# Hash products in 64-row tiles, the exponential's bias from the minimum, and experts in pairs

## The diff under test

The hash product of four 128x32 tiles becomes eight of 64x32: each takes 64 rows of the doubled q or k and 192 positions, and the two row halves write to two banks of PSUM, one of them the bank of the attention output. So the hashes wait for that output's scaling, and their waits stand ahead of the block's last transpose. The bias is computed from the minimum alone. VectorE fetches the half tile of block 4 too. For the second head GpSimd scales the bits before it makes the low part of q. The experts run in pairs (two turns together), and the last slot is filled in two halves, the first one after six of the twelve tiles of the slot sums.

```diff
-        hash_ps = ps[:, 7, 0:HC]
+        hash_ps = ps[:, 6:8, 0:HC // 2]
...
-        LATE = (0, 2)
+        LATE = (0, 2, 4)
...
         def fill(eng, n):
             s = slot_of(n)
-            if n < WIN0:
+            if n == SLOTS - 1:
+                for y in range(2):
+                    eng.wait_ge((half_summed, slot_sums)[y], 1)
+                    eng.dma_start(w2_sb(n // 2)[:, 4 * y:4 * y + 4, :], w2_d[n // 2][:, 4 * y:4 * y + 4, :])\
+                        .then_inc((half_got, w_got[s])[y], DMA)
+            elif n < WIN0:
...
-            low_q(1, 1, both_second)
             pool.wait_ge(k_low, 2)
             scale_bits(1)
+            pool.wait_ge(bits_scaled, 1)
+            low_q(1, 1, both_second)
...
             def hashes(src):
                 for j in range(NQ):
-                    last = nc.tensor.matmul(hash_ps[j * QUAD:(j + 1) * QUAD, :], proj_w,
-                                            src[:, j % 2, (j // 2) * HC:(j // 2 + 1) * HC], start=True, stop=True)
+                    for y in range(2):
+                        rows = slice(y * D, (y + 1) * D)
+                        first = (j // 2) * HC + y * (HC // 2)
+                        last = nc.tensor.matmul(hash_ps[j * QUAD:(j + 1) * QUAD, y, :], proj_w[rows, :],
+                                                src[rows, j % 2, first:first + HC // 2], start=True, stop=True)
                 last.then_inc(hash_ready, 1)
...
                     for j in range(HALF):
                         kt = b * HALF + j
+                        if kt == TILES - 1:
+                            meanwhile()
...
-                    transpose_probs(m, p)
+                    hashing = p == TILES - 2 and within(m, 2)
+
+                    def hashes_can_run():
+                        if hashing:
+                            pe.wait_ge(qk_in[r], (k + 2) * 2 * DMA)
+                            pe.wait_ge(hash_taken, m + 2)
+                            if within(m, -1):
+                                pe.wait_ge(x_scaled, m)
+
+                    transpose_probs(m, p, hashes_can_run)
...
-                    if p == TILES - 2 and within(m, 2):
-                        pe.wait_ge(qk_in[r], (k + 2) * 2 * DMA)
-                        pe.wait_ge(hash_taken, m + 2)
+                    if hashing:
                         hashes(both)
-                    if p == TILES - 1 and within(m, -1):
+                    if p == TILES - 1 and within(m, -1) and not within(m, 2):
                         pe.wait_ge(x_scaled, m)
...
             expert_turn(0)
-            for e in range(E):
+            expert_turn(1)
+            for e in range(0, E, 2):
+                for x in (e, e + 1):
+                    if x + 2 < E:
+                        expert_up(x + 2)
+                    expert_down(x)
                 if e + 2 < E:
-                    expert_up(e + 2)
-                if e + 1 < E:
-                    expert_turn(e + 1)
-                expert_down(e)
-                if e == 1:
+                    expert_turn(e + 2)
+                    expert_turn(e + 3)
+                if e == 0:
                     turn_c(0)
...
                 dve.wait_ge(min_found, g + 1)
+                nc.vector.tensor_scalar(exp_bias[:, r, p:p + 1], low, EMPTY, low, ALU.is_lt, ALU.mult)
                 nc.vector.tensor_scalar(exp_scale[:, r, p:p + 1], low, EMPTY, -1.0, ALU.is_lt, ALU.mult)\
-                    .then_inc(scale_found, 1)
-                dve.wait_ge(scale_found, g + 1)
-                nc.vector.tensor_scalar(exp_bias[:, r, p:p + 1], low, exp_scale[:, r, p:p + 1], -1.0, ALU.mult, ALU.mult)\
                     .then_inc(min_ready, 1)
```

More of the change, by code:

```diff
@@ L214, in kernel_program @@
         min_found = sem("min_found")
-        scale_found = sem("scale_found")
         min_ready = sem("min_ready")
@@ L226, in kernel_program @@
         wout_first = sem("wout_first")
+        half_got = sem("half_got")
+        half_summed = sem("half_summed")
         xt_ready = sem("xt_ready")
@@ L478, in _ @@
             for n in range(SLOTS - 2, WOUT0 + 2):
-                if n == SLOTS - 1:
-                    sp.wait_ge(slot_sums, 1)
-                elif n >= SLOTS:
+                if n >= SLOTS:
                     e, second = divmod(slot_of(n), 2)
@@ L585, in scores, with transpose_probs @@
                 last.then_inc(scores_ready, 1)
-            def transpose_probs(m, p):
+            def transpose_probs(m, p, meanwhile=lambda: None):
                 for b in range(2):
@@ L645, in body @@
                         scores(*target(m, r, k, p))
-                    transpose_probs(m, p)
+                    hashing = p == TILES - 2 and within(m, 2)
[6 more added lines that the diff above has]
+                    transpose_probs(m, p, hashes_can_run)
                     if p == 0 and within(m, -1):
                         pe.wait_ge(v_in[1 - r], (k + r) * DMA)
+                        pe.wait_ge(hash_taken, min(m + 2, HEADS) if isinstance(m, int) else m + 2)
                         times_v(m - 1, 1 - r, 0)
@@ L726, in _ @@
                                         x_sb[:, CH * e:CH * (e + 1), t, :], start=(tile < NQ), stop=(tile >= NT - NQ))
+                if tile == TILES - 1:
+                    last.then_inc(half_summed, 1)
             last.then_inc(slot_sums, 1)
@@ L763, in expert_down @@
                 got(pe, 2 * e + 1)
+                if 2 * e + 1 == SLOTS - 1:
+                    pe.wait_ge(half_got, DMA)
                 pe.wait_ge(sel_taken, e + 1)
@@ L998, in mins @@
                 dve.wait_ge(min_found, g + 1)
+                nc.vector.tensor_scalar(exp_bias[:, r, p:p + 1], low, EMPTY, low, ALU.is_lt, ALU.mult)
                 nc.vector.tensor_scalar(exp_scale[:, r, p:p + 1], low, EMPTY, -1.0, ALU.is_lt, ALU.mult)\
-                    .then_inc(scale_found, 1)
-                dve.wait_ge(scale_found, g + 1)
-                nc.vector.tensor_scalar(exp_bias[:, r, p:p + 1], low, exp_scale[:, r, p:p + 1], -1.0, ALU.mult, ALU.mult)\
                     .then_inc(min_ready, 1)
             def take_hashes():
-                nc.vector.tensor_scalar(bits[:, :], hash_ps, 0.0, bit_less, ALU.is_gt, ALU.subtract)\
+                nc.vector.tensor_scalar(bits[:, :].rearrange("p (y n) -> p y n", y=2), hash_ps, 0.0, bit_less, ALU.is_gt, ALU.subtract)\
                     .then_inc(hash_taken, 1)
@@ L1125, in _ @@
                     0.0, None, ALU.max).then_inc(sel_taken, 1)
-                if e == 0:
+                if e == 1:
                     dve.wait_ge(c_steps, 6)
@@ L1129, in _ @@
                                           c_abs.unsqueeze(2).broadcast_to([P, NT, NQ, SL])).then_inc(c_ready, 1)
-                if e == 1:
+                if e == 3:
                     low_c(0)
@@ L1204, in laid_out @@
         consts[0:d, at + c:at + c + bits] = proj
+        consts[d:2 * d, at + c:at + c + bits] = proj
     at += quad
```

## The program it belongs to

```python
q_bucket, k_bucket = bits(q @ proj > 0), bits(k @ proj > 0)      # 6 bits each
scores = where(q_bucket == k_bucket, scale * q @ k.T, -1e9)
attn = exp(scores - max(scores)); attn /= attn.sum(-1) + 1e-9
x = attn @ v                                                     # -> [1536, 512]
logits = x @ phi                                                 # [1536, 32]
d, c = softmax(logits, 0), softmax(logits, 1)
slot_in = d.T @ x                                                # 4 slots per expert
for e in range(8): slot_out[e] = relu(slot_in[e] @ w1[e]) @ w2[e]
x = c @ slot_out
h = x @ w_in; out = (h * sigmoid(1.702 * h)) @ w_out
```

## The kernel as it stood

| what | before |
|---|---|
| median of three runs | 452.67 us |
| the profiled execution's own time | 450.95 us |
| its span | 449.2 us |
| TensorE matmul busy | 438.2 us (98%) |
| VectorE busy | 281.1 us (63%) |
| ScalarE busy | 241.9 us (54%) |
| GpSimd busy | 131.9 us (29%) |
| minima of the scores (L997), VectorE | 96 of 954 ns |
| exponentials (L865), ScalarE | 96 of 991 ns |

### Its profile

How to read it: one execution, slowest core, us unless ns; L and a number is a source line. 1 busy time by engine, 2 the same in 40 slices (tenths; PEclk the granted TensorE clock), 3 DMA queues, 4 the chain that set the end, 5 groups by cost and what they waited for, 6 DMA issues and landing times.

```text
span 449.2 us, 8064 instructions
## 1 busy us (share of the span) xinstructions
PE 438.2 (98%) x2889; PEld 321.2 (72%) x2889; DVE 281.1 (63%) x594; ACT 241.9 (54%) x487; POOL 131.9 (29%) x102
## 2 busy tenths in 40 slices
PE   8799999999999999999989999999999999999996
PEld 6667777677677776777766654367888888888885
DVE  3776766767667676676752511049996676647561
ACT  5777877878777787777863411049332321222211
POOL 2667655675556755567000000000000000000000
PEclk9899999999999999999999999999999999999999
DMA  4374553445534455356508389991000200020002
GB/s 169 115 267 131 185 194 110 169 136 183 188 116 173 134 181 183 121 171 233 194 25 312 153 329 399 407 391 67 1 1 1 93 1 1 1 93 1 1 0 93
DMA packets 27512, 64.29 MB, mean 143 GB/s; under 512 B 2912, under 2 KB 7008, under 8 KB 26976
## 3 DMA queue, kind: packets, MB, share of 16 engines
q1 hardware_dynamic: 27200, 63.38, 39.9%
q10 hardware_dynamic: 288, 0.59, 0.4%
HBM read 57.87 MB, written 3.15 MB: 136 GB/s over the span
## 4 chain that ended last, share of the span: by engine, by line
PE 93%; DMA 2%; DVE 2%; ACT 1%; SPq 1%; issue 1%; POOL 0%; ACTq 0%; DVEq 0%
PE ps L583 17%; PE ps L603 15%; PE ps L593 13%; PE ps L844 10%; PE ps L846 10%; PE ps L845 10%; PE ps L767 3%; PE ps L748 3%; PE ps L573 2%; PE ps L823 2%; PE ps L568 2%; DMA arena<-in_qk 1%; PE ps L675 1%; PE ps L612 1%; ACT arena L865 1%; PE ps L809 1%
## 5 line engine op out<-in xcount | busy, mean ns | idle before, releaser
L997 DVE TENSOR_REDUCE low_raw<-ps 128x1 f32<-128x768 f32 x96 | 91.6, 954 | 56.3 <-PE ps L583 54.5
L865 ACT ACTIVATE arena<-ps,exp_bias,exp_scale 128x768 f32<-128x768 f32 x96 | 95.1, 991 | 17.1 <-DVE exp_bias L1002 16.4
L583 PE MATMUL ps<-stack_b,stack_a 96*128 96x384 f32 (+1 forms) x384 | 93.1, 365 | 4.0 <-ACT arena L865 3.0
L859 ACT COPY arena<-ps 128x384 f32<-128x384 f32 x160 | 69.9, 479 | 33.0 <-PE ps L593 32.9
L583 PEld LDWEIGHTS ps<-stack_b,stack_a 96*128 96x128 f32 (+1 forms) x384 | 63.1, 191 | 32.7 <-ACT arena L865 17.7
L593 PE MATMUL ps<-const,arena 128*128 128x128 f32 x576 | 79.4, 274 | 1.3 <-ACT arena L859 1.3
L844 PE MATMUL ps<-w_high,g_high 128*128 128x512 f32 x192 | 75.0, 391 | 0.7 <-DVE g_low L1162 0.7
L845 PE MATMUL ps<-w_low,g_high 128*128 128x512 f32 x192 | 74.7, 389 | 0.0
L846 PE MATMUL ps<-w_high,g_low 128*128 128x512 f32 x192 | 74.7, 389 | 0.0
L593 PEld LDWEIGHTS ps<-const,arena 128*128 128x128 f32 x576 | 69.4, 141 | 5.2 <-ACT arena L865 1.5
L974 ACT ACTIVATE arena<-ps 128x512 f32<-128x512 f32 x48 | 28.3, 601 | 76.9 <-PE ps L823 76.9
(11 more groups left out here) (116 smaller groups left out, 411.4 us busy)
## 6 DMA issues: line engine op xcount, KB each, us to landing
ring_lo<-in_moe_w SPq DMA_DIRECT2D x6, 2048.0 KB, 11.9
ring_lo<-in_moe_w SPq DMA_DIRECT2D x12, 1024.0 KB, 5.7
arena<-in_qk SPq DMA_DIRECT2D x31, 384.0 KB, 3.4
arena<-in_moe_w SPq DMA_DIRECT2D x3, 2048.0 KB, 8.8
out<-ring_lo SPq DMA_DIRECT2D x12, 256.0 KB, 2.1
arena<-in_v SPq DMA_DIRECT2D x15, 192.0 KB, 2.4
x_sb<-in_moe_w SPq DMA_DIRECT2D x1, 2048.0 KB, 8.9
ring_lo<-in_moe_w_in SPq DMA_DIRECT2D x1, 2048.0 KB, 22.2
```

Of the source, the lines that this page charges most:

```text
L583: last = nc.tensor.matmul(s_ps[p % 2][:, c, :], a[r][0:used, rows], b[r][0:used, cols], start=(a is stack_a1), stop=(a is stack_a2))
L859: nc.scalar.copy(probs_t[:, place(r, p), b * HALF:(b + 1) * HALF, :], ring[b].rearrange("p (a s) -> p a s", a=HALF)).then_inc(t_taken[b], 1)
L865: nc.scalar.activation(probs[:, p % 2, :].rearrange("p (c s) -> p c s", c=2), s_ps[p % 2], ACT.Exp, bias=exp_bias[:, r, p:p + 1], scale=ex ...
L997: nc.vector.tensor_reduce(low, s_ps[p % 2], axis=AX.XY, op=ALU.min).then_inc(min_found, 1)
```

## Forecast, written ahead of the run

TensorE was taken to set the pace, 98% busy, with the exponential as close next limit. Heads 4.2 us, minus 0.5 for VectorE, plus start 0.8 and experts 0.3, gave 4.8 us less: 447.9 us, range 445.3 to 451.3.

## Timing with the edit

Run time went down by 1.4%.

The changed kernel takes 445.03 us (median of six runs, 444.47 to 446.13), beside 452.30 us for the kernel before (six runs): a ratio of 0.9856, 95% interval 0.9836 to 0.9876. It is faster by 1.4%, or 7.3 us. The profiled execution took 444.47 us with a span of 442.7 us, 6.5 us under the span before.

A forecast was written before the change was run, and what follows sets the result against it.

The forecast's parts named there:

- The hashes' tile: Each head's hashing: with the array's two row halves working side by side, streaming halves, about 0.35 us less per head.
- the gap of 0.17 us: Ahead of each head's hashes, put down to issue: should vanish with the waits ahead of the last transpose.
- The next limit: In each head, the exponential ends 0.15 us before TensorE's scores; with the shorter bias about 0.3 of 0.5 us kept.
- the dependent step: In each head's bias computation: taking the bias straight from the minimum removes a step of some 0.2 us.
- VectorE's third half tile: VectorE, full at this point in the heads, gets another half tile (estimated 0.5 us): 0.5 us lost in all.
- The start: Second head's scores wait 0.81 us for hash bits; scaling these before the low part of q saves 0.8 us.
- The experts: Expert turns cost 0.37 us each; pairs may save 0.1 us each, less an exposed fetch per pair: 0.3 us.
- The refill of x's place by halves: Weight refill into x's place: shortens nothing, as TensorE never waits for weights there.
- The way to "not faster": Head hashes: sixteen at 54 ns take 0.86 us, earlier wait stalls, exponentials 0.1 us later: 453.3 us; slower 0.07, within 0.3% 0.10.

## Review

### Why the prediction was right in its direction and too small in its size

The prediction gave 447.9 us, with 445.3 to 451.3 us as the range; measured were 445.03 us, just under it. It asked for 4.8 us less, the spans show 6.5 us less and the medians 7.3 us. Put to the kernel before as it ran in the same rounds (452.30 us), its 4.8 us would have been 447.5 us and its lower bound 444.9 us, so the result lies at the very edge of the range. By the spans the heads gave 4.1 us where 3.7 were expected, the start 1.5 instead of 0.8 and the experts 0.9 instead of 0.3.

**The main cause.** The change shortens a head from 14.07 to 13.80 us, and it takes two edits together. TensorE's scores of a block can start only when ScalarE is through with the exponential two blocks before. Before, two lines between the scores of the next head's first block and those of its third were equally long: TensorE's own instructions took 3.70 us (seen in the changed kernel with the wide hashes put back, where the exponential is 0.33 us early), and the chain of minimum, scale, bias and exponential took 3.72 us (seen with the narrow hashes alone, where TensorE waits 0.21 us for it). The 64x32 tiles shorten the first line, the bias from the minimum the second. The narrow hashes alone left the head at 14.08 us and took 1.2 us off the 451.3 us; everything but the narrow hashes left it at 14.05 us; the change without its new bias left it at 14.07 us. The narrow hashes and the new bias in the kernel before gave 13.84 us a head and 446.4 us, 4.9 us less than before. By the traces of the kernel before and the changed one, 13 heads give 0.27 us each, 3.5 us, and the two heads' work behind the last hashes gives 0.57 us: 4.1 us in all.

**The hashes' tile (estimated 0.35 us less a head).** Right: the row halves work side by side, and the group fell from 0.85 to 0.56 us, 0.29 us. It was said that the gap of 0.17 us ahead of the hashes would vanish with their waits moved forward. It didn't: 0.17 us before and after. It stands where TensorE changes from 128x128 tiles to another shape: behind six transposes the hashes or the products with v start 0.75 us after the transposes' start, and scores, of the same 128x128 shape, 0.58 to 0.60 us after it. The Trainium skill, TensorEngine Tiling (Array Packing), Key Properties, says that a change of tiling mode drains the engine; the traces agree, and moving the waits took nothing off the gap.

**The next limit (0.3 us a head kept).** The number held (0.27 us), its reason only half, so part of it is luck. The prediction took the 0.15 us between the end of the exponential and the start of the scores, both in the kernel before, as slack. It isn't: scores that do wait for an exponential start no sooner than that either (the first ones of the kernel before, idle for 1.89 us, start 0.15 us behind the exponential's end and 0.06 us behind the end of its read-out). ScalarE reads out the sum in a row of 0.19 us of its own, which ended 0.05 us before the scores. So before the change there was nothing to spare, and the hashes alone could win nothing. And the dependent step, taken as 0.2 us, is worth 0.29 us of the chain: it goes out twice, once from the steps ahead of the output's scaling, which then lets the next minimum start earlier (0.99 instead of 1.17 us behind the start of its scores), and once from the steps behind that minimum.

**VectorE's third half tile (0.5 us lost).** Wrong in sign. The prediction charged 0.5 us for VectorE's extra copy. With the fetch put back on ScalarE the head took 13.84 us instead of 13.80: the move wins 0.04 us a head, some 0.5 us by the traces, and the medians can't tell it from nothing. VectorE's copy fits in front of the bits, and its next minimum is early enough, since the product with v lies between it and TensorE's need.

**The start (0.8 us).** The wait of 0.81 us that the second head's first scores had for their hash bits is gone, and the first hashes of the loop come 1.5 us sooner. But the cause named, GpSimd's order, isn't what the runs show: with the old order and the new bias (the narrow hashes and the bias in the kernel before) the wait had already fallen to 0.24 us, and those hashes came at 22.06 us, against 21.80 us in the changed kernel and 23.31 us before, at the same granted clock of 0.72. From the second hashes to the first ones of the loop are 15.05 us before and 14.19 us with those two edits. The narrow hashes aren't needed for it (13.85 us with the wide ones put back in the changed kernel), so the new bias carries most of it. The order's own share is about 0.26 us: with narrow hashes, the new bias and ScalarE's fetch the old order took the 14.19 us and the new one 13.93 us, and the last 0.24 us of waiting for the bits went with it.

**The experts (0.3 us).** Too small: 0.87 us. The two transposes that turn a hidden layer (a turn) save about what was said, 0.59 us for two turns together instead of twice 0.37; left out was that a down product right behind an up product of the same tile shape takes 1.72 us instead of 1.85 behind a turn. A pair in the middle takes 7.61 instead of 7.90 us. The exposed fetch that the prediction set against each pair comes only at the two ends, ahead of the first pair and behind the last (there 0.16 us of idle TensorE). With the second turn and the fetch ahead of it, the third up product comes 0.56 us later behind the first one than before; the first and the last pair win 0.57 and 0.54 us. The whole is worth 0.87 us only while the weights keep up: in two other kernels with paired experts an up product waited for its weights, and the stretch won 0.48 and 0.54 us. The refill of x's place by halves was never undone alone; in neither the kernel before nor the changed one does TensorE wait for weights there, so what it does stays open.

**The way to "not faster".** The prediction's strongest rival held that small tiles go out no faster than 54 ns apart, as the expert products of 256 columns do. The sixteen hash instructions of 192 columns disprove it: one lasts 0.32 us, all take 0.56 us, so on average they follow each other by 16 ns ((0.56 - 0.32) / 15). The 54 ns go with the columns: the experts' down products of 512 columns take twice that, 108 ns each (16 in 1.72 us). The other half of the rival, the hashes' earlier wait for the scaled attention output, exists: it cost 0.08 us a head (transposes of 0.90 instead of 0.82 us) wherever the bias was still computed from the scale, and nothing with the new bias.

### What to carry to other kernels

When two engines' lines meet again and again in a loop, measure the length of each between two meetings before valuing an edit: where they are level, shortening one wins nothing, and two edits that are each worth nothing can win their full size together. An exponential with an accumulated sum has a read-out row behind it, so look for that row, and for a group that does wait, before calling a gap slack. Compare starts only at the same granted clock. Put groups of one tile shape next to each other on TensorE; each change of shape shows as a gap and a slower next group.

### What the runs showed of the hardware

- Eight 64x32 tiles work side by side in fp32: the same product took 0.56 us as sixteen instructions of 192 columns (0.32 us each), and 0.85 us as eight of 384 columns in 128x32 tiles (0.50 us each).
- A read-out row of 0.19 us follows each exponential that sums its output; scores that waited for it started 0.15 us behind the exponential's own end.
- The weights can be late by execution: in two of the four profiled kernels with paired experts one up product started 0.3 to 0.4 us late, put down in one of them to the fetch of its weights and in the other with its weight load idle for 1.04 us behind that fetch.
- The granted clock of the start differs between profiled executions: a mean of 0.72 or 0.50 from 12 to 18 us, each time behind an idle TensorE of 1.76 to 1.90 us that waited for the first exponential; 1.00 was granted when that gap began. At 0.50, the lower level all along, the stretch between the second hashes and the first hashes of the loop took 15.10 to 15.41 us; at 0.72 it took 13.79 to 14.19 us in kernels with the new bias and 15.05 us in the kernel before. Two kernels that differ up to there only in the engine that fetches one half tile took 15.10 us at 0.50 and 14.19 us at 0.72, so most of that 0.9 us is the clock's.
